# Late weight pieces moved to other units, a branch moved before the last wait, and the head reordered in pairs of items

## What was changed

Three things change. In layer 2, the last two of the six left-over weight pieces are split in units 7 and 8 instead of 4 and 5, on ScalarE and GpSimd. SyncE reads the flag before the last store's wait and branches around the general path (a slow path for extreme gates, not taken here) before it waits for the last store; ScalarE reads the flag ahead of layer 2. In the head, items 2 and 3 are computed as a pair, the scan of item 4 moves behind the rest of item 3 on VectorE, and the first four windows of layer 1 are written out together with the second half of the head, with the order of layer 1's weight pieces changed to match.

```diff
@@ -56,7 +56,7 @@
 ROUNDS = 1 + 2 * KT
 
 
-ORDER1 = [m + UNITS * out for m in range(UNITS) for out in range(2)]
+ORDER1 = [0, 1, 8, 2, 9, 3, 10, 4, 11, 5, 12, 6, 13, 7, 14, 15]
 ORDER2 = [0, 1, 8, 2, 3, 9, 4, 5, 10, 6, 7, 11, 12, 13, 14, 15]
 STEPS2 = [2, 4, 5, 6, 8, 9, 10, 12, 13, 14]
 
@@ -67,6 +67,9 @@
 OWN_SLOTS = range(LAST_BLOCK + 5, LAST_BLOCK + 11)
 SLOT_AGAIN = {N1 - 5: LAST_BLOCK + 2, N1 - 4: LAST_BLOCK + 3, N1 - 3: OWN_SLOTS[0], N1 - 2: LAST_BLOCK + 4, N1 - 1: OWN_SLOTS[1]}
 X2_STEPS = [3, 4, 6]
+
+
+LATE_PIECES = {0: [10], 1: [11], 2: [12], 3: [13], 7: [14], 8: [15]}
 
 
 class Layout:
@@ -471,12 +474,14 @@
                 load_x2(i + 2)
                 store2(i)
             store2(BLOCKS - 2)
-            store2(BLOCKS - 1)
             sp.wait_ge(flag_set, 1)
             flag = sp.value_load(okflag[0:1, 0:1], min_val=0, max_val=P)
+            store2(BLOCKS - 1)
+            with sp.If(flag < P):
+                sp.wait_ge(stored2, 16 * KT * BLOCKS)
+                general.sync_program(sp, qT, kT, fT, vT, xT, x1T, w1, w2, outT)
+
             sp.wait_ge(stored2, 16 * KT * BLOCKS)
-            with sp.If(flag < P):
-                general.sync_program(sp, qT, kT, fT, vT, xT, x1T, w1, w2, outT)
 
         @block.gpsimd
         def _(pool):
@@ -576,10 +581,9 @@
                     split_w2(STEPS2.index(t))
                 if t in X2_STEPS:
                     split_x2(0, X2_STEPS.index(t))
-            late_pieces = range(len(STEPS2), PIECES)
-            for off, piece in enumerate(late_pieces):
-                rational_step(0, off, [piece])
-            run2(pool, rational_step, 1 + UNITS, UNITS + 2, done=len(late_pieces), peel=1)
+            for off in range(UNITS + 1):
+                rational_step(0, off, LATE_PIECES.get(off, ()))
+            run2(pool, rational_step, UNITS + 1, UNITS + 2, done=UNITS + 1, peel=1)
 
         @block.scalar
         def _(act):
@@ -764,20 +768,36 @@
             invert(2)
             round_y(0)
             copy_keys(0)
+            invert(3)
             round_y(1)
+            copy_keys(1)
+            gate_steps(4)
             split_w1(0)
-            invert(3)
-            copy_keys(1)
             round_y(2)
+            round_y(3)
             copy_keys(2)
-            gate_steps(4)
             split_w1(1)
-            round_y(3)
+            copy_keys(3)
+            gate_steps(5)
+            spline_in(0)
             invert(4)
-            copy_keys(3)
             split_w1(2)
-            gate_steps(5)
-            for n in range(N1 + LAG1):
+            spline_hi(0)
+            spline_in(1)
+            spline_hi(1)
+            copy_keys(4)
+            split_w1(3)
+            spline_in(2)
+            spline_hi(2)
+            invert(5)
+            split_w1(4)
+            round_y(4)
+            spline_in(3)
+            spline_hi(3)
+            gate_steps(6)
+            split_w1(5)
+            split_w1(6)
+            for n in range(WINDOW, N1 + LAG1):
                 i, stage = window_of(n) if n < N1 else (None, None)
                 if n >= TILES + LAG1 and n % TILES == LAG1:
                     for o in range(KT):
@@ -803,11 +823,11 @@
                     split_w2(STEPS2.index(t))
             act.wait_ge(coef_loaded, 32)
             act.wait_ge(b_abs_set, 1)
-            late_pieces = range(len(STEPS2), PIECES)
-            for off, piece in enumerate(late_pieces):
-                rational_step(0, off, [piece], ends_first=(off == LAG2 - 1))
-            run2(act, rational_step, 2 + R2, UNITS + LAG2, done=len(late_pieces), peel=1)
+            act.wait_ge(flag_set, 1)
             flag = act.value_load(okflag[0:1, 0:1], min_val=0, max_val=P)
+            for off in range(UNITS + 1):
+                rational_step(0, off, LATE_PIECES.get(off, ()), ends_first=(off == LAG2 - 1))
+            run2(act, rational_step, UNITS + 1, UNITS + LAG2, done=UNITS + 1, peel=1)
             with act.If(flag < P):
                 general.scalar_program(act, half, shift, floor, a_bc, b_abs, acc, h_pair)
 
@@ -962,25 +982,39 @@
             mask(0)
             scan(2)
             mask(1)
+            scan(3)
             rest_y(0)
             newton(2)
             scale_queries(2)
-            scan(3)
-            rest_y(1)
-            mask(2)
             newton(3)
             scale_queries(3)
+            mask(2)
+            mask(3)
+            rest_y(1)
             rest_y(2)
-            mask(3)
-            scan(4)
             rest_y(3)
             states(0)
-            newton(4)
-            scale_queries(4)
             states(1)
+            scan(4)
             states(2)
             states(3)
-            for n in range(N1):
+            spline_join(0)
+            newton(4)
+            spline_lo(0)
+            scale_queries(4)
+            spline_join(1)
+            mask(4)
+            spline_lo(1)
+            scan(5)
+            spline_join(2)
+            spline_lo(2)
+            newton(5)
+            scale_queries(5)
+            rest_y(4)
+            states(4)
+            spline_join(3)
+            spline_lo(3)
+            for n in range(WINDOW, N1):
                 i, stage = window_of(n)
                 if stage == 3:
                     rest_y(i)
@@ -1184,26 +1218,34 @@
             transposes(0)
             outputs(1)
             transposes(1)
+            deltas(0)
             scores(2)
-            deltas(0)
+            scores(3)
             outputs(2)
+            outputs(3)
             transposes(2)
-            scores(3)
+            transposes(3)
             deltas(1)
-            outputs(3)
-            transposes(3)
             deltas(2)
-            due = 0
-            for n in range(N1):
+            spline_first(0)
+            deltas(3)
+            spline_first(1)
+            transposes(4)
+            spline_first(2)
+            scores(4)
+            spline_second(0)
+            second_half(4)
+            spline_first(3)
+            spline_second(1)
+            due = LAG1
+            for n in range(WINDOW, N1):
                 i, stage = window_of(n)
                 spline_first(n)
-                if n == 0:
-                    deltas(3)
                 if stage == 0:
                     first_half(i)
                 if stage == 2:
                     second_half(i)
-                if n >= LAG1 and n not in HOLD:
+                if n not in HOLD:
                     spline_second(due)
                     due += 1
                 if n == LAST_BLOCK + 2:
```

## The computation

```python
f = 1.0 / (1.0 + np.exp(-f_logit))                 # (4, 8, 768, 48): batch, heads, tokens, width
for t in range(S):
    state = f[:, :, t, :, None] * state + np.einsum('bhd,bhe->bhde', k[:, :, t], v[:, :, t])
    y[:, :, t] = np.einsum('bhd,bhde->bhe', q[:, :, t], state)
x = y as (3072 tokens, 384)
h = x @ w_in                                       # layer 1: 384 -> 2048
g = np.where(h >= 1, h, np.where(h <= -1, 0.0, (h + 1) ** 2 / 4))
x = g @ w_out                                      # 2048 -> 384
h = x @ w_in2                                      # layer 2, the same shapes
P = a[0] + a[1] * h + a[2] * h**2 + a[3] * h**3
Q = 1.0 + np.abs(b[0]) * np.abs(h) + np.abs(b[1]) * h**2
out = (P / (Q + 1e-06)) @ w_out2
```

## Where the time went without the edit

| | |
|---|---|
| time, median of 3 runs | 930.59 us (928.19 to 931.43) |
| profiled execution: its own time, its span | 931.32 us, 929.6 us |
| mean granted TensorE clock | 0.985 |
| TensorE busy | 894.3 us (96%) |
| VectorE, ScalarE, GpSimd busy | 666.1, 632.3, 277.8 us |
| TensorE's share of the chain that ended last | 79% |
| TensorE's first matmul; first layer product | 12.87 us; 38.42 us |
| last matmul starts; last output store issued | 922.36 us; 923.41 us |
| SyncE's branch around the general path | 926.6 us |

### Its profile

The page is one execution under the profiler, slowest core; times in us unless marked ns, Lnnn a source line. Parts: engine busy times, 40 slices in busy tenths (PEclk is TensorE's granted clock), DMA queues, the critical chain, the costliest instruction groups (busy, mean ns, idle before and its releaser), DMA issues.

```text
span 929.6 us, 13243 instructions
## 1 busy us (share of the span) xinstructions
PE 894.3 (96%) x4786; PEld 737.5 (79%) x4786; DVE 666.1 (72%) x813; ACT 632.3 (68%) x821; POOL 277.8 (30%) x202
## 2 busy tenths in 40 slices
PE   4799999999999999999999998999999999999996
PEld 3577788888888888888888886888888888888884
DVE  7866656655655566565344799889899889889883
ACT  5566665556555655655577796888787888887881
POOL 3455500000010000000055487235344244353223
PEclk9699999999999999999999998999999999999999
DMA  6434313212211211110233221001001001000001
GB/s 190 117 96 133 103 35 97 58 35 62 59 35 36 85 55 49 58 37 1 69 102 88 83 68 35 1 35 34 0 34 34 23 11 34 34 0 0 34 0 38
DMA packets 27513, 48.72 MB, mean 52 GB/s; under 512 B 5312, under 2 KB 8384, under 8 KB 27456
## 3 DMA queue, kind: packets, MB, share of 16 engines
q1 hardware_dynamic: 27456, 48.00, 17.3%
HBM read 36.18 MB, written 9.44 MB: 49 GB/s over the span
## 4 chain that ended last, share of the span: by engine, by line
PE 79%; DVE 8%; ACT 5%; issue 4%; POOL 3%; POOLq 0%; DMA 0%; SPq 0%; DVEq 0%; ACTq 0%
PE acc L1121 18%; PE acc L1165 18%; PE h_pair L1104 17%; PE at_pair L1143 10%; PE h_pair L1143 10%; PE at_pair L1044 2%; DVE growth L838 2%; PE at_pair L1063 2%; PE at_pair L1058 2%; DVE g L909 1%; POOL g_lo L548 1%; POOL w_lo L527 1%; ACT t L656 1%; ACT t L653 1%; DVE guess L856 1%
## 5 line engine op out<-in xcount | busy, mean ns | idle before, releaser
L548 POOL TENSOR_TENSOR g_lo<-g,g_hi 128x1024 fp32r<-128x1024 f32 x48 | 116.7, 2432 | 222.9 <-DVE t L938 218.4
L909 DVE SCALAR_TENSOR_TENSOR g<-h_pair,t 128x512 f32<-128x512 f32 x96 | 66.4, 691 | 142.1 <-ACT t L656 141.9
L653 ACT ACTIVATE t<-h_pair,half 128x512 f32<-128x512 f32 x96 | 66.0, 688 | 101.1 <-PE h_pair L1104 99.9
L1104 PE MATMUL h_pair<-x_hi,w_hi 128*128 128x512 f32 x288 | 113.6, 394 | 2.8 <-DVE x_lo L902 2.5
L507 POOL TENSOR_TENSOR k_s<-k_in,growth 128x512 f32<-128x512 f32 x22 | 29.0, 1316 | 289.0 <-DVE growth L838 288.2
L1165 PE MATMUL acc<-g_hi,w_hi 128*128 128x512 f32 x288 | 112.5, 390 | 1.9 <-POOL g_lo L548 1.9
L1104 PE MATMUL h_pair<-x_hi,w_lo 128*128 128x512 f32 x288 | 112.9, 392 | 0.0
L1104 PE MATMUL h_pair<-x_lo,w_hi 128*128 128x512 f32 x288 | 112.8, 392 | 0.0
L1165 PE MATMUL acc<-g_lo,w_hi 128*128 128x512 f32 x288 | 112.1, 389 | 0.0
L1165 PE MATMUL acc<-g_hi,w_lo 128*128 128x512 f32 x288 | 112.1, 389 | 0.0
L1121 PE MATMUL acc<-g_hi,w_hi 128*128 128x512 f32 x264 | 107.5, 407 | 0.0
(11 more groups left out here) (142 smaller groups left out, 2053.9 us busy)
## 6 DMA issues: line engine op xcount, KB each, us to landing
w_raw<-w SPq DMA_DIRECT2D x32, 384.0 KB, 3.4
f_in<-fC SPq DMA_DIRECT2D x48, 96.0 KB, 2.9
k_in<-kC SPq DMA_DIRECT2D x48, 96.0 KB, 2.4
q_in<-qC SPq DMA_DIRECT2D x48, 96.0 KB, 2.3
mlp_out<-o_sb SPq DMA_DIRECT2D x18, 256.0 KB, 3.3
x_raw<-mlp_out SPq DMA_DIRECT2D x6, 768.0 KB, 4.4
outT<-o_sb SPq DMA_DIRECT2D x18, 256.0 KB, 2.0
v_in<-vC SPq DMA_DIRECT2D x22, 192.0 KB, 2.5
```

The source lines that it names most:

```text
L548: nc.gpsimd.tensor_tensor(g2_lo[r][:, :, :], g2[r][:, :, :], g2_hi[r][:, :, :].bitcast(F32), ALU.subtract).then_inc(lo2_ready, 1)
L653: nc.scalar.activation(t1[n % 2][:, :], h1[n % 2], ACT.Relu, scale=0.5, bias=half[:, :]).then_inc(relu1_ready, 1)
L909: nc.vector.scalar_tensor_tensor(out=g1[n % 2][:, :], in0=h1[n % 2], scalar=1.0, in1=t1[n % 2][:, :], op0=ALU.max, op1=ALU.min).then_inc(g ...
L1104: mm = nc.tensor.matmul(h1[n % 2], w[:, at:at + P], x[:, kt, cols], start=(kt == 0 and j == 0), stop=(kt == KT - 1 and j == 2))
```

## A guess before measuring

TensorE, 96% of the span busy, was taken as the bound, so only its start, holes and end could move the time. 930.6 - 6 (second layer's hole) - 4 (head) - 1 (end) = 919.5 us, between 914 and 925.5.

## Measured

Run time went down by 1.2%.

The kernel after takes 919.2 us (median of 4, 917.95 to 920.04) against 930.88 us before (928.19 to 931.43). The ratio is 0.9879 with a 95% interval of 0.9856 to 0.9903. A second set of runs on another chip gave 918.93 against 929.57 us, ratio 0.9886 (0.9862 to 0.9909).

What follows compares the result with a forecast made beforehand.

Steps and rivals of the forecast that it cites:

- the scan of item 4: Head: on VectorE it runs ahead of the last x_lo, 1.27 us idle and 2.58 us long, delaying the first layer product.
- The hole at the second block: Layer 2: GpSimd's late weight pieces delay the last x_lo; moving two to units 7 and 8 gains 6 us.
- The term was 5.9 us: Layer 2, 570 to 580 us: 27 matmuls short of full slices, at 5/23 us each, 5.9 us.
- The head: First layer product up to 6 us sooner, VectorE's work ahead of it about 32 instead of 38.4 us; 4 us taken.
- both score products together: Head: with scan 3 before the rest of item 0, both score products go together, ahead of the first layer product.
- The allowance of 2 us: Head: start up to 6 us sooner but 4 taken, as VectorE still owes states, scan, queries, mask and spline joins.
- The strongest way to the other side: Head: TensorE waits on VectorE several times, each hole holding the clock low, for 14 us: 934 us; slower given 0.02.
- The clock in the head: Head: TensorE, though starting sooner, will again start at the low clock; part of why 4 us is taken.
- The end: End: SyncE branches 3.0 us before the span ends, after the last store landed; branching during its flight hides about 1 us.

## Review

### Why the prediction was right, and where its terms were off

The forecast was 919.5 us, as 6 us from the second block of layer 2, 4 from the head and 1 from the end; measured were 919.2 and 918.9 us in two sets of runs, against 930.9 and 929.6 before. (930.6 less these 11 us is 919.6; the forecast's sum is 0.1 us off.)

**Main cause.** TensorE is busy 96% of the span, so the time follows its start, its holes and the end. The change takes three pieces of standing time off it. With the late weight pieces moved alone the kernel took 925.5 us, with the head alone 925.3 us, with SyncE's branch alone 928.0 us, each beside 929.5: 4.0, 4.2 and 1.5 us, 9.7 us together beside 10.6 us for the whole change. The traces, compared place by place, give 3.8, 4.5 and 2.1 us.

**The hole at the second block: mechanism right, size too large.** At the second block of layer 2 TensorE waited 3.2 us for the last low part of the block's inputs, x_lo, which GpSimd computes. The forecast said that GpSimd's late weight pieces stood ahead of it in GpSimd's queue. They did: GpSimd worked without a pause for 24 us, two pieces among it, until this x_lo was done. With the pieces moved the wait is 0.6 us; with them put back into the kernel after it is 3.2 us again, and the kernel takes 922.9 us; with one directly ahead of the last x_lo it is 5.5 us, and the kernel takes 925.5 us. The term was 5.9 us because all the matmuls missing in 10 us of one trace were counted, those missing by a clock of 0.50 after the hole too. In that trace they were really missing: it took 47.0 us from the fifth to the tenth unit, against 41.5 us after, 5.5 us more. But its clock was the lowest of all. Of seven traces with the same 3.2 us hole three kept 1.00 behind it and took 44.1 us, and the four others 45.4 to 47.0 us. So the hole is worth 2.6 us and the clock behind it 0 to 2.9 us, 1.2 on the mean: 3.8 us, beside 4.0 us timed (3.1 to 5.8 by the ratio's interval).

**The head: total right, one reason wrong.** The forecast was a start of the first layer product up to 6 us sooner and 4 us of it kept; the start came 5.8 us sooner in one pair of traces, 5 us on the mean of three traces with the old head and five with the new, and 4.2 us were kept. It named first the scan of item 4, which stood ahead of the last x_lo of the head on VectorE. That scan moved alone brought the start only 1.05 us forward, since VectorE then stood for ScalarE, which rounds item 3 at 34.7 us, and the kernel took 930.3 us, no gain. The other reason given, both score products together, held: the pairing of items 2 and 3 brings the start to 32.6 us. With the pairing and the moved scan, but the old order of windows, the kernel took 926.9 us, with new holes for keys, queries and state terms. Joining the windows of layer 1 with the rest of the head, and the order of its weight pieces with them, is worth the rest, down to 925.3 us. The allowance of 2 us for what VectorE still owed was the right kind of term. The strongest way to the other side, several waits in the head with a low clock behind each, 14 us in all, came only as a trace of it: holes of 1.4 and 2.0 us and a clock of 0.79 over 5 us, with TensorE still 5.8 us ahead there.

**The clock in the head: wrong, at little cost.** The forecast had TensorE start again at the low clock. It started at 1.00 in the profiled execution, though the clock in the head differs between executions of the same code. Over ten executions the mean clock after was 0.996, over seventy before 0.988. But small matmuls in the holes of the kernel before brought its clock to 0.995 and the time only from 929.6 to 928.3 us, not clear of noise (ratio 0.9975 to 1.0002), since TensorE then waited 3.2 instead of 1.6 us for VectorE. So of the 10.6 us the clock carries about 1 us at the second block; how much of the head's 4.2 us it carries stays open.

**The end: right, a little low.** The forecast was that SyncE's branch, 3.0 us before the end and behind the last store's landing, would hide about 1 us when run while the store is in flight. The stretch from the last 18 matmuls to the end shrank from 10.9 to 8.7 us over all traces, 2.1 us; timed alone it was 1.5 us (0.2 to 2.7). The branch does run while the last store is in flight.

An error of 2 us in one term and errors of 0.2 to 1 us the other way in the two others largely cancelled: part of the close hit is luck. And the forecast saving of 11 us stands between two measured ones, 11.7 and 10.6 us in the two sets of runs, so its agreement to 0.3 us in one of them means no more than that.

### What to carry to other kernels

Where one engine is the bound, look at each of its holes for what its releaser's own queue holds between the last idle time there and the releasing job. A backlog over several units makes a hole, and so does one long job directly ahead; idle time earlier doesn't help, and a job with slack can go behind. A sooner start is kept only if the next jobs of the engines that feed it are brought forward as well: here the start alone kept 2.5 of about 5 us, and with the order behind it rearranged 4.2. Count a low clock behind a hole as a chance, not as part of the hole (here 0 to 2.9 us behind the same 3.2 us hole), look at more than one trace, and see whether the next wait would have swallowed it.

### What the hardware showed that was not expected

- The clock behind the same hole: 3.2 us of standing were followed by 0.50 over 5 us in the trace before, by 0.58 to 0.88 in three traces and by 1.00 in three others with the same hole. The one hole of 5.5 us was followed by 0.66. Mean clock and time of the 70 executions of the kernel before go together (correlation -0.84): 24 of them below 0.9865 average 930.5 us, 19 above 0.9895 average 927.6 us. The Trainium skill, "TensorE: Matmul & The Clock Gate", section "Part 1: The HAM clock gate", says that the throttle is the default state, released by activity, and that the count of slow matmuls of one kernel differs from run to run with the phase of the gate at its start. The traces agree that the same code gets a different clock from run to run, and that small matmuls in the holes raise the mean clock (0.988 to 0.995); that it is the phase, no run here shows.
- The same weight piece of three subtractions took GpSimd 2.13 us (at 485.66 us, beside layer 1) and 5.08 us (at 571.60 us, beside layer 2's chain on VectorE), and VectorE's first step of that chain 2.3 us instead of 1.28 us beside GpSimd's work. A piece's price is that of its place.
